# First tokens' norm and last head's sums moved to other engines, between attention and the MLPs

## What was changed

Nothing that is computed changes. For the first 512 tokens: PE sums the squares of all four chunks itself (16 small products in place of 4, behind head 10's last slot), and Pool's three additions fall away, as does the shortened sum of heads 9 and 10, for which PE had taken a separate last term; the mean comes four DVE steps earlier; the root is taken behind head 11's third key tile rather than its last; DVE normalises straight from PSUM, two chunks after maximum 4 and two after maximum 9 of the slots of head 13, and ACT's copy falls away; head 12's denominators come one slot later; all four chunks are rounded in head 14; Pool makes the rests of x. Head 15's five additions of exponentials go from Pool to DVE, around the rest of the first weights.

```diff
-        def n_add(h):
-
-            return 4 if h in (9, 10) else 5
...
+            def rest_of_x(c):
+                pool.wait_ge(x_rounded, c + 1)
+                g.tensor_tensor(x_lo[:, c, :], xn[:, c, :], x_hi[:, c, :].bitcast(F32),
+                                ALU.subtract).then_inc(x_rest, 1)
...
-            for h in range(FIRST, BH):
+            for h in range(FIRST, BH - 1):
...
-                if h == 9:
-                    add_squares(0, 1)
-                if h == 10:
-                    add_squares(0, 2)
-                    add_squares(0, 3)
-                if live(h) and n_add(h) == 5:
                     add(h, 5)
+
+            for c in range(DT):
+                rest_of_x(c)
...
-                    if h == 11 and kt == 5:
+                    if h == 11 and kt == 2:
                         root(0)
-                    if h == 13 and kt == 0:
-                        copy_rr()
-                    if h in (14, 15) and kt == 0:
-                        round_x(0, 2 * (h - 14))
-                        round_x(0, 2 * (h - 14) + 1)
+                    if h == 14 and kt < 2:
+                        round_x(0, 2 * kt)
+                        round_x(0, 2 * kt + 1)
...
+            def add_last(i):
+
+                dve.wait_ge(exped, U * (BH - 1) + 2 * i + 2)
+                if i == 1:
+                    dve.wait_ge(den_done, BH - 2)
+                else:
+                    dve.wait_ge(added_last, i - 1)
+                t = acc[(BH - 1) % 2]
+                d.tensor_tensor(t[:], (p_of(BH - 1, 0) if i == 1 else t)[:], p_of(BH - 1, i)[:],
+                                ALU.add).then_inc(added_last, 1)
...
                 if h == BH - 1:
-                    for c in range(DT):
-                        rest_of_x(0, c)
-                    rest_of_wi(0, 0, 0, IN1)
+                    add_last(1)
+                    add_last(2)
                 for w in range(2, U):
...
-                    if h == 11 and w == 8:
-                        mean_squares(0, 7)
+                    if h == 11 and w == 5:
+                        mean_squares(0, psum[:, 7, G_TOK - 4:G_TOK])
                     if h == 12 and w == 5:
                         reciprocal_rms(0)
+                    if h == 13 and w in (4, 9):
+                        if w == 4:
+                            dve.wait_ge(rr_wide, 1)
+                            dve.wait_ge(par_in, 3 * DMA)
+                        for c in range(2):
+                            normalise(0, c if w == 4 else 2 + c, psum[:, 7, :])
                 if live(h + 1):
                     join_max(h + 1)
                 if odd:
                     first_max(GO)
-                if h in (13, 14):
-                    if h == 13:
-                        dve.wait_ge(rr_copied, 1)
-                        dve.wait_ge(par_in, 3 * DMA)
-                    normalise(0, 2 * (h - 13), rr_row[:])
-                    normalise(0, 2 * (h - 13) + 1, rr_row[:])
                 if live(h - 1):
                     finish(h - 1)
...
+            add_last(3)
+            rest_of_wi(0, 0, 0, IN1)
+            add_last(4)
+            add_last(5)
             rest_of_wi(0, 1, 1, IN1)
...
                 if h == 12:
-                    pe.wait_ge(rr_copied, 1)
-                pe.wait_ge(added, added_by(h + 1))
-                parts = [acc[h % 2]] if n_add(h) == 5 else [acc[h % 2], p_of(h, KT - 1)]
+                    pe.wait_ge(xn_set, DT)
+                if h < BH - 1:
+                    pe.wait_ge(added, added_by(h + 1))
+                else:
+                    pe.wait_ge(added_last, KT - 1)
...
+            def sum_first_squares():
+
+                pe.wait_ge(sq_act, DT)
+                for j in range(4):
+                    for c in range(DT):
+                        last = t.matmul(psum[:, 7, G_TOK - 4 + j:G_TOK - 3 + j], xn[:, c, P * j:P * j + P], ones[:, 0:1],
+                                        start=(c == 0), stop=(c == DT - 1))
+                last.then_inc(summed, 1)
...
-                if h == 11 and kt == 2:
-
-                    pe.wait_ge(rden_set, 4 * 9 + 1)
-                    pe.wait_ge(cl_dve, 4 * (NPAIR - 1) + 1)
-                    sum_squares(0, 7)
                 if kt == 5:
...
+                    if h == 10:
+                        sum_first_squares()
...
-                if kt == 2 and live(h - 1):
+                if kt == (3 if h == 13 else 2) and live(h - 1):
                     denominators(h - 1)
```

More of the change, by code:

```diff
@@ L100, in attention_and_mlps @@
             "scored", "max_scored", "max_taken", "m_turned", "m_copied"))
-        exped, pv_unit, added, den_done = (sem(n) for n in ("exped", "pv_unit", "added", "den_done"))
+        exped, pv_unit, added, added_last, den_done = (sem(n) for n in (
+            "exped", "pv_unit", "added", "added_last", "den_done"))
         m_set, rden_set, x_set = sem("m_set"), sem("rden_set"), sem("x_set")
@@ L124, in attention_and_mlps @@
         h_all = sb("h_all", [P, G_TOK])
-        sq = [sb(f"sq{i}", [P, G_TOK]) for i in range(2)]
+        sq = sb("sq", [P, G_TOK])
         ms, rms, rr = sb("ms", [P, 4]), sb("rms", [P, 4]), sb("rr", [P, 4])
         xn = sb("xn", [P, DT, G_TOK])
-        rr_row = sq[1]
         par_in = sem("par_in")
@@ L134, in attention_and_mlps @@
         act_step, h_dve = sem("act_step"), sem("h_dve")
-        sq_act, sq_pool, summed, ms_set, rms_set, rr_set, rr_wide, rr_copied = (sem(n) for n in (
-            "sq_act", "sq_pool", "summed", "ms_set", "rms_set", "rr_set", "rr_wide", "rr_copied"))
+        sq_act, sq_pool, summed, ms_set, rms_set, rr_set, rr_wide = (sem(n) for n in (
+            "sq_act", "sq_pool", "summed", "ms_set", "rms_set", "rr_set", "rr_wide"))
         xn_set, x_rounded, x_rest = sem("xn_set"), sem("x_rounded"), sem("x_rest")
@@ L150, in live @@
             return 0 <= h < BH
-        def n_add(h):
-            return 4 if h in (9, 10) else 5
         def added_by(h):
-            return sum(n_add(i) for i in range(h))
+            return (KT - 1) * h
         def p_of(h, kt):
@@ L352, in add_squares @@
                 if c == 1:
-                    wait(pool, summed, gr)
+                    pool.wait_ge(summed, gr)
                 else:
-                    pool.wait_ge(sq_pool, 3 * gr + c - 1)
-                g.tensor_tensor(sq[0][:], xn[:, 0, :] if c == 1 else sq[0][:], xn[:, c, :],
+                    pool.wait_ge(sq_pool, 3 * (gr - 1) + c - 1)
+                g.tensor_tensor(sq[:], xn[:, 0, :] if c == 1 else sq[:], xn[:, c, :],
                                 ALU.add).then_inc(sq_pool, 1)
-            for h in range(FIRST, BH):
+            for h in range(FIRST, BH - 1):
                 G = (h + 3) // 2
@@ L415, in exp @@
                         oh, ok = divmod(o, KT)
[L416 to L419, removed]
+                        act.wait_ge(added, added_by(oh) + max(ok, 1))
                 s.activation(p_of(h, kt)[:, HALF * e:HALF * e + HALF], psum[:, n % NS, 0:HALF], ACT.Exp,
@@ L464, in root @@
                 s.activation(rms[:], ms[:], ACT.Sqrt).then_inc(rms_set, 1)
-            def copy_rr():
-                act.wait_ge(rr_wide, 1)
-                s.activation(rr_row[:], psum[:, 7, :], ACT.Copy).then_inc(rr_copied, 1)
             def round_x(gr, c):
@@ L654, in turn_rows, with mean_squares @@
                 d.transpose(rows_t[:].rearrange("p h t -> p (h t)"), flat4(hot)).then_inc(cl_dve, 1)
-            def mean_squares(gr, bank):
+            def mean_squares(gr, sums):
                 dve.wait_ge(summed, gr + 1)
-                d.tensor_scalar(ms[:], psum[:, bank, 0:4], 1.0 / DM, EPS_RMS, ALU.mult, ALU.add).then_inc(ms_set, 1)
+                d.tensor_scalar(ms[:], sums, 1.0 / DM, EPS_RMS, ALU.mult, ALU.add).then_inc(ms_set, 1)
             def reciprocal_rms(gr):
@@ L778, in group_dve @@
                     if more(g) and j == 0:
-                        mean_squares(g + 1, 2)
+                        mean_squares(g + 1, psum[:, 2, 0:4])
                     if more(g) and j == 1:
@@ L854, in denominators @@
                 if h == 12:
-                    pe.wait_ge(rr_copied, 1)
-                pe.wait_ge(added, added_by(h + 1))
-                parts = [acc[h % 2]] if n_add(h) == 5 else [acc[h % 2], p_of(h, KT - 1)]
[L858 to L861, removed]
+                    pe.wait_ge(xn_set, DT)
[3 more added lines that the diff above has]
+                    pe.wait_ge(added_last, KT - 1)
+                for e in range(2):
+                    last = t.matmul(ps_den[D * e:D * e + D], ones[:, 0:D], acc[h % 2][:, HALF * e:HALF * e + HALF],
+                                    start=True, stop=True)
                 last.then_inc(den_done, 1)
@@ L884, in cluster @@
                 last.then_inc(assigned, 1)
+            def sum_first_squares():
[5 more added lines that the diff above has]
+                last.then_inc(summed, 1)
             def sum_squares(gr, bank):
```

(4 more changed lines are left out.)

## What the kernel has to compute

```python
mask = q_assign[:, :, :, None] == k_assign[:, :, None, :]
scores = np.where(mask, scale * np.matmul(q, k.transpose(0, 1, 3, 2)), -1000000000.0)
attn = np.exp(scores - np.max(scores, axis=-1, keepdims=True))
attn = attn / (np.sum(attn, axis=-1, keepdims=True) + 1e-09)
x = np.matmul(attn, v)                      # turned to 1536 tokens x 512
...
rms = np.sqrt(np.mean(x * x, axis=-1, keepdims=True) + 1e-06)
xn = x / rms * rms_g
g = xn @ w_gate
x = (g * (1.0 / (1.0 + np.exp(-g))) * (xn @ w_val)) @ w_out
...
r = np.maximum(x @ w_in, 0.0)
out = (s * (r * r) + b) @ w_out2
```

## Where the time went without the edit

| | |
|---|---|
| time, median of 3 | 822.5 us |
| the profiled execution, its span | 822.31 us, 820.5 us |
| PE busy, DVE, ACT, Pool | 96%, 63%, 42%, 26% of the span |
| mean granted PE clock | 0.991 |
| Pool busy from 60 to 195 us | 12.8 to 14.6 of every 15 us |
| PE's share of the chain that ended last | 89% |
| DVE normalise, x4 (0.742 to 2.309 us) | 5.9 us in all |
| ACT loads of a function table around the root | 2 of 1.28 us, at 193.07 and 194.59 us |
| PE's last attention product ends, first MLP product starts | 249.93 us, 251.87 us |
| DVE rest of the first weights, 128x1024 | 2.83 us from 248.99 us; the second one 1.22 us |

### One profiled run, no edit

One profiled execution on the slowest core, in us unless ns is written; L12 is line 12 of the kernel. 1 busy time (PEld: TensorE's weight loads), 2 busy tenths in 40 slices (PEclk: granted clock), 3 DMA queues, 4 the chain that ended last, 5 costly groups with the idle time before them and its releaser, 6 DMA issues.

```text
span 820.5 us, 11599 instructions
## 1 busy us (share of the span) xinstructions
PE 788.6 (96%) x3753; PEld 605.7 (74%) x3753; DVE 517.6 (63%) x880; ACT 341.8 (42%) x591; POOL 209.6 (26%) x153
## 2 busy tenths in 40 slices
PE   2799999999899999999999999999999999999997
PEld 0566666665656888878888888878888888878886
DVE  2667777765777646476775554567775654566664
ACT  4356776677553322243334322243433232233331
POOL 4299999987763200000000100000000000000000
PEclk9999999999999999999999999999999999999999
DMA  5234344442223332223234323222233423123321
GB/s 157 75 106 120 91 114 121 117 101 59 64 88 97 115 115 77 77 78 103 87 105 163 119 82 110 72 81 83 97 115 116 152 92 105 61 77 103 102 87 55
DMA packets 38006, 80.82 MB, mean 99 GB/s; under 512 B 6232, under 2 KB 10328, under 8 KB 37968
## 3 DMA queue, kind: packets, MB, share of 16 engines
q1 hardware_dynamic: 37776, 80.26, 31.5%
q10 hardware_dynamic: 192, 0.10, 0.1%
HBM read 62.98 MB, written 3.15 MB: 81 GB/s over the span
## 4 chain that ended last, share of the span: by engine, by line
PE 89%; DVE 4%; POOL 3%; issue 2%; ACT 1%; DMA 0%; ACTq 0%; DVEq 0%; SPq 0%; POOLq 0%
PE psum L982 8%; PE psum L988 8%; PE psum L983 8%; PE psum L844 7%; PE psum L1000 5%; PE psum L1001 5%; PE psum L1015 5%; PE psum L1016 5%; PE psum L1006 5%; PE psum L1020 5%; PE psum L834 5%; PE psum L961 4%; PE psum L962 4%; PE psum L966 4%; PE psum L819 3%; PE psum L822 3%
## 5 line engine op out<-in xcount | busy, mean ns | idle before, releaser
L613 DVE TENSOR_REDUCE m_half<-psum 128x1 f32<-128x384 f32 x192 | 104.2, 557 | 67.9 <-PE psum L834 67.4
L348 POOL TENSOR_TENSOR acc<-acc,p_all 128x768 f32<-128x768 f32 x62 | 116.4, 1877 | 8.4 <-ACT p_all L420 3.3
L420 ACT ACTIVATE p_all<-psum 128x384 f32<-128x384 f32 x192 | 87.6, 487 | 68.6 <-PE psum L822 66.5
L982 PE MATMUL psum<-x_hi,q 128*128 128x512 f32 x288 | 112.8, 392 | 1.9 <-DVE k L675 1.9
L983 PE MATMUL psum<-x_hi,k 128*128 128x512 f32 x288 | 112.6, 391 | 0.0
L738 DVE TENSOR_TENSOR acc<-p_all,psum 128x512 f32<-128x512 f32 x36 | 24.7, 687 | 126.9 <-ACT p_all L536 126.9
L484 ACT ACTIVATE q<-raw 128x512 fp32r<-128x512 f32 x84 | 53.1, 632 | 109.9 <-PE psum L1020 68.8
L834 PE MATMUL psum<-k,q 80*128 80x384 f32 x192 | 77.1, 409 | 15.4 <-DMA k<-rows_t 9.5
L536 ACT ACTIVATE p_all<-psum 128x512 f32<-128x512 f32 x36 | 21.6, 599 | 163.6 <-PE psum L988 163.6
L675 DVE TENSOR_TENSOR k<-raw,q 128x512 fp32r<-128x512 f32 (+1 forms) x84 | 78.4, 933 | 0.0
L988 PE MATMUL psum<-x_lo,q 128*128 128x512 f32 x288 | 77.8, 392 | 0.0
(11 more groups left out here) (121 smaller groups left out, 1456.2 us busy)
## 6 DMA issues: line engine op xcount, KB each, us to landing
raw<-w_dram SPq DMA_DIRECT2D x132, 256.0 KB, 3.0
raw<-w_dram SPq DMA_DIRECT2D x36, 512.0 KB, 3.6
raw<-qk_dram SPq DMA_DIRECT2D x8, 768.0 KB, 4.7
vv<-v_dram SPq DMA_DIRECT2D x8, 384.0 KB, 3.5
k<-k SPq DMA_DIRECT2D x8, 384.0 KB, 3.5
q<-lo SPq DMA_DIRECT2D x8, 384.0 KB
x_t<-x_h SPq DMA_DIRECT2D x32, 96.0 KB, 2.3
out_dram<-p_all SPq DMA_DIRECT2D x12, 256.0 KB, 2.4
```

Of the source, the lines that this page charges most:

```text
L348: g.tensor_tensor(acc[h % 2][:], first[:], p_of(h, i)[:], ALU.add).then_inc(added, 1)
L420: s.activation(p_of(h, kt)[:, HALF * e:HALF * e + HALF], psum[:, n % NS, 0:HALF], ACT.Exp, scale=SCALE).then_inc(exped, 1)
L613: d.tensor_reduce(m_half[:, w // 2, w % 2:w % 2 + 1], ps_max[w % NM], AX.X, ALU.max).then_inc(max_taken, 1)
L982: t.matmul(bank, wi_hi[par][:, q], x_hi[:, c, :], start=(c == 0), stop=False)
```

## Measured

The kernel now needs 0.9% less time.

The changed kernel takes 812.83 us (median of 4 runs, 812.39 to 814.34) against 820.97 us before (median of 4, 818.84 to 822.78): ratio 0.991, interval 0.9881 to 0.9938. The profiled execution took 812.39 us with a span of 810.4 us, 10.1 us less than the span before; the executions of the kernel before spread over 4 us, and the profiled one was among its longer ones.

A forecast was written before the change was run, and what follows sets the result against it. PE was taken to set the pace from head 9 to the first MLP product, with three waits and clock falls costing about 11 us. 2.7 + 4.3 + 2.4 - 1.6 = 7.8 us gained, less 0.8: 815.5 us, range 811 to 820.5.

The forecast's parts named there:

- deduction of 0.8 for new waits: Taken off the summed gain of 7.8 us, for new small waits the change might bring.
- Root ahead of other PE work: Root moved in front of products with v and denominators: 1.1 us wait and 1.65 us clock back, nearly whole.
- Normalising in DVE's gaps: Normalising moved into DVE's idle gaps: 2.3 us wait and 2.24 us clock back, less a little if Pool slows it.
- the way to a slower kernel: Pool's additions stretch normalisings to 2.3 us, PE waits, one-column products drop the clock: 827 us; slower given 0.07.
- Junction: Before the first MLP product: two thirds of 1.9 us wait and 1.68 us clock gained, 2.4 us.
- Squares on PE: 12 more small PE products cost 3.1 us, less a 0.51 us wait and about 1.0 us of last terms: net 1.6.
- Rival: Stated with the follow-ups: unloaded Pool made the gain; with three parts undone most stays, 813 to 816 us; no chance given.

## Looking back

### Why the prediction was right, and where its terms were off

**The main cause.** In the kernel before, PE waited three times near the end of the attention, for a maximum behind DVE's normalising (2.3 us), for the first MLP weights' rest (1.9 us), and for an exponential behind the root's table loads (1.1 us), and in the traced execution its granted clock fell behind each. The change takes all three waits away. Undoing the three parts of it that act on them, together, took the kernel from 812.83 back to 822.57 us (821.75 us for the kernel before, timed beside it) and put the same three waits back, to a tenth of a microsecond; in its trace they cost 6.4 us, by the spacing of PE's heads (from one recurring group of products to the next). The largest share is the normalising: with it alone undone the kernel took 817.45 us, with the root alone undone 815.46 us.

**Total: right.** I forecast 815.5 us in a range of 811 to 820.5; 812.83 was measured, a gain of 8.1 us where the sum gave 7.8 before a deduction of 0.8 for new waits. For that deduction the trace shows 0.34 us at most, in the stretch where head 12's denominators moved. Part of the match is luck. I read the clock's share of the gain from one execution, and these falls of the clock do not come in every one: the kernel before ran from 816.05 us (mean granted clock 1.000) to 823.36 us (0.989). Between the two traced executions the same terms measured more on either side: 12.5 us gained for the 9.4 forecast, 2.8 us lost for 2.4.

**Root ahead of other PE work, 2.7 us: right.** Putting only the root back cost 2.6 us in the medians, and 3.5 us in its stretch of the trace, half of it wait and half clock. Its two table loads of 1.28 us are still there; behind the third key tile PE has products with v, denominators and maxima to do meanwhile.

**Normalising in DVE's gaps, 4.3 us: near in size, half the reason.** Undoing it alone cost 4.6 us in the medians; in its trace 2.5 us of that is the wait, with no fall of the clock behind it, and 1.6 us a fall of the clock elsewhere. Between the traces of before and after this stretch gained 5.3 us: I had read the clock from 225 us on, and it was already at 0.52 from 222.5 to 225 us. I put the gain down to the place, and named as the way to a slower kernel that Pool's additions stretch the operation there to 2.3 us. Place alone does not do it: in the same gaps, but with the row read from an SBUF copy, a pair took 4.46 us and the kernel 820.16 us, the whole gain lost. Read from PSUM a pair took 1.40 us beside the same additions of Pool. I had not seen that the change of source, which looks like the saving of one ACT copy of 0.59 us, is what takes the collision away. The Trainium skill (SBUF — State Buffer, section Who interferes with whom) states that a DVE instruction with two SBUF inputs contends with a GpSimd (Pool) instruction that reads SBUF, and one with at most one SBUF input, outside the modes that use two ports, does not. These traces agree: 0.74 us each from PSUM beside Pool, up to 2.31 us from SBUF beside Pool, and 0.74 us from SBUF while Pool is idle.

**Junction, 2.4 us by moving rests to Pool and sums to DVE: the size was too small, the reason not the only one.** The traces show 2.03 us up to the first MLP product and 1.6 us of clock behind it, 3.6 us in all. DVE's rest of the first weights, too, is shorter: 2.83 us beside Pool's additions before, 1.21 us with Pool idle after. But with the old division of work put back alone the kernel took 813.79 us, and PE did not wait at all, since normalising and rounding now end sooner and DVE has the weights' rest ready 2.3 us ahead of PE. The wait of 1.9 us returns only when the early normalising is undone too: the stretch up to the first MLP product is then 2.0 us longer than in the changed kernel, with the junction alone undone 0.02 us, with the normalising alone 0.4 us. So about 1.6 us are saved by either of two parts. The three single undoings (2.6 + 4.6 + 1.0 = 8.2 us) fall short of the joint one (9.7 us) by nearly as much, but these times hold falls of the clock of different lengths too, so that the agreement shows little.

**Squares on PE, a cost of 1.6 us net: mis-sized.** I priced twelve more products at 3.1 us, less a wait and less the last terms that fell away, and left the clock out. The products themselves took 2.7 us more (3.73 against 1.02 us). But the stretch with them grew by 3.1 us, and less the 0.65 us by which the stretch ahead of it got shorter the net cost is 2.5 us and not 1.6, because the clock fell to its lower level for about 3 us behind the 32 short passes (score products of 0.53 us in place of 0.34), though PE waited for nothing. With the squares of one chunk only, 8 passes, the clock stayed up and the kernel took 808.93 us, 3.9 us less; in its trace the stretch is 4.1 us shorter, 2.7 us for the products and 1.4 us for the clock. So the squares on PE, which come with the early root, give back 2 to 3 us of what the rest gains. I had named the clock here only among the ways to a slower kernel.

**Rival.** That Pool, freed of three additions of squares, brought the gain is refuted: with these still off Pool and the other three parts undone the kernel took 822.57 us, 1.0026 times the kernel before (1.0006 to 1.0046).

### What to carry to other kernels

Where a second engine streams from SBUF all the time, look at the durations of one DVE operation in its trace: a range such as 0.742 to 2.309 us for one shape can be a collision, as it was here, and reading one operand from PSUM (0.74 us steadily) can be worth more than moving the operation. Here waits of PE of 1.1 to 2.3 us cost about as much again in the clock behind them in some executions, and 32 tiny passes cost 1.4 us of it without any wait, so price both from the windows behind a similar event. An edit's time alone can mislead when falls of the clock differ between executions: compare stretch by stretch. Two parts that remove the same wait must not be added up; undo each alone and both together.

### What was not expected of the hardware

The clock fell at or right behind 32 passes of products of one column (3.73 us of them; 4.03 and 4.67 us in the two traces where it fell while they ran) with PE busy all the while, in all six traces that have them, and not in the one with 8 such passes (1.05 us). How long it stayed down differed: the stretch took 18.6 us in three of the six, 19.85, 20.17 and 21.39 us in the others, though up to these products the kernels make PE do the same. Whether the number of these products or the time they take decides it was not tried. Behind equal waits it fell in one execution and not in another (2.28 us behind the normalising: 0.68 over 7 us in the kernel before, 1.00 over 10 us with only the normalising undone), and the runs of the kernel before spread over 7 us (816.05 to 823.36, the mean granted clock from 1.000 to 0.989), against 0.8 us in four runs where neither waits nor the long run of short products were left. What decides it in one execution was not tried.
